# Later strides of the dense attention, splits spread over a step, and two jobs moved to ScalarE

## What was changed

The place of the first woven job goes from 24 to 36. GpSimd no longer casts the w_out blocks from the fourth on: ScalarE does, one block in each of its steps 2 to 14, behind `nonlinear` at place 12. GpSimd's split of w_in stays at the start of a step, and its split of w_out goes to place 12. ScalarE instead of GpSimd normalizes both halves of the first woven job, head by head. Copies of the results go from place 0 to place 3, the preparation on VectorE for the next phase from place 8 to 14, and `sum_x2(0)` on GpSimd one step later.

```diff
--- before.py
+++ after.py
@@ -20,7 +20,7 @@
 EARLY = 3
 
 CAST = 2
-FIRST_PLACE, STRIDE = 24, 36
+FIRST_PLACE, STRIDE = 36, 36
 MASKED = -3.0e38
 
 
@@ -608,9 +608,6 @@
 
             def split_w_out(f):
                 raw = w_raw[:, w_slot(f), 1, :]
-                if f >= EARLY:
-                    pool.wait_ge(w_out_loaded[w_slot(f)], 16 * w_turn(f))
-                    nc.gpsimd.tensor_copy(wout_hi(f), raw).then_inc(w_hi_out, 1)
                 pool.wait_ge(w_hi_out, f + 1)
                 nc.gpsimd.tensor_tensor(wout_lo(f), raw, wout_hi(f).bitcast(F32), ALU.subtract).then_inc(w_out_ready, 1)
 
@@ -674,17 +671,17 @@
             split_w_in(2)
             for mm in range(M0):
                 for f in range(NF):
-                    if mm == 0 and f + EARLY < NF:
-                        split_w_in(f + EARLY)
-                    if mm == 0 and f + CAST < NF:
-                        split_w_out(f + CAST)
                     for pos in range(24 * (NF * mm + f), 24 * (NF * mm + f + 1)):
+                        if pos % 24 == 0 and mm == 0 and f + EARLY < NF:
+                            split_w_in(f + EARLY)
+                        if pos % 24 == 12 and mm == 0 and f + CAST < NF:
+                            split_w_out(f + CAST)
                         for half in range(2):
                             n = job_at(pos - 22 - 10 * half)
-                            if there(n):
+                            if there(n) and n > FIRST:
                                 normalize(n, half)
                     if mm == M0 - 1:
-                        if f == 10:
+                        if f == 11:
                             sum_x2(0)
                         if f == 12:
                             sum_rows(0)
@@ -1026,6 +1023,13 @@
                                      bias=exp_bias[:, n % 2, h:h + 1], accum_out=total[:, n % 2, h:h + 1]
                                      ).then_inc(exp_done, 1)
 
+            def normalize(n, half):
+                act.wait_ge(inv_ready, 2 * nth(n) - 1 + half)
+                for h in range(4 * half, 4 * half + 4):
+                    last = nc.scalar.activation(probs[:, n % 2, h, :], probs[:, n % 2, h, :], ACT.Copy,
+                                                scale=inv_total[:, n % 2, h:h + 1])
+                last.then_inc(probs_ready, 1)
+
             def copy_x_hi(n):
                 act.wait_ge(attended, nth(n))
                 x = bank_x[:, 0:HP * QT].rearrange("p (k t) -> p k t", k=HP)
@@ -1208,16 +1212,21 @@
             for h in range(4, 8):
                 exp(FIRST, h)
             split_w_out_hi(2)
+            normalize(FIRST, 0)
             act.wait_ge(table_loaded, 1)
             for mm in range(M0):
                 for f in range(2 if mm == 0 else 0, NF):
                     step = NF * mm + f
-                    if f == LAG and mm:
-                        copy_result(mm - 1, 0)
-                        copy_result(mm - 1, 2)
                     for place in range(24):
+                        if step == 2 and place == 22:
+                            normalize(FIRST, 1)
+                        if place == 3 and f == LAG and mm:
+                            copy_result(mm - 1, 0)
+                            copy_result(mm - 1, 2)
                         if place == 12:
                             nonlinear(mm, f)
+                            if mm == 0 and f + 1 < NF:
+                                split_w_out_hi(f + 1)
                         attention_at(24 * step + place)
                         if place == 0:
                             split_g_hi((step - 1) // NF, (step - 1) % NF)
@@ -1360,14 +1369,14 @@
                     copy_pT(n - 1, 0)
                 for hp, late in enumerate((6, 8, 13, 16)):
                     n = job_at(place - late)
-                    if there(n):
+                    if there(n) and n > FIRST:
                         mask_and_max(n, hp)
                 n = job_at(place - 18)
                 if there(n - 1):
                     copy_pT(n - 1, 1)
                 for half in range(2):
                     n = job_at(place - 20 - 10 * half)
-                    if there(n):
+                    if there(n) and (half or n > FIRST):
                         invert(n, half)
 
             def gate(mm, f):
@@ -1529,12 +1538,13 @@
                 for f in range(2 if mm == 0 else 0, NF):
                     step = NF * mm + f
                     for place in range(24):
-                        if place == 0 and f == LAG and mm:
+                        if place == 3 and f == LAG and mm:
                             copy_result(mm - 1, 1)
                             copy_result(mm - 1, 3)
                         attention_at(24 * step + place)
                         if place == 8:
                             split_g_lo((step - 1) // NF, (step - 1) % NF)
+                        if place == 14:
                             if mm == M0 - 1:
                                 if f in X2_STEPS:
                                     split_x2_lo(0, X2_STEPS[f])
```

## The program it belongs to

```python
# attention, chunk 32, left context 16, right context 8, 8 memory keys
for c in range(nc):
    l_start, r_end = max(0, c * 32 - 16), min(S, c * 32 + 32 + 8)
    k_full = concatenate([mem_k, k[:, :, l_start:r_end]], axis=2)
    v_full = concatenate([mem_v, v[:, :, l_start:r_end]], axis=2)
    scores = scale * matmul(q_c, k_full.transpose(0, 1, 3, 2))
    a = exp(scores - max(scores)); a = a / (sum(a) + 1e-09)
    out[:, :, c * 32:c * 32 + 32] = matmul(a, v_full)
x = out.transpose(0, 2, 1, 3).reshape(B * S, H * D)
# first layer
r = maximum(x @ w_in, 0.0); x = (s * (r * r) + b) @ w_out
# second layer
h = x @ w_in2; out = (h * (1.0 / (1.0 + exp(-1.702 * h)))) @ w_out2
```

## Where the time went without the edit

| what | before |
|---|---|
| time, median of 3 runs | 1155.91 us (1155.61 to 1156.03) |
| the profiled execution's own time | 1156.27 us |
| its span in the trace | 1154.4 us |
| TensorE matmul busy | 1135.4 us, 98% |
| VectorE, ScalarE, GpSimd busy | 858.3 (74%), 611.6 (53%), 422.4 us (37%) |
| TensorE busy from 30 to 62 us | 24.44 of 32 us |
| granted TensorE clock, 50 to 56 us | 0.50 in each slice of 2 us |
| granted TensorE clock, 56 to 58 us, and 62 to 1154 us | 0.82, and 1.00 |
| TensorE busy, 112 to 122 and 152 to 162 us | 8.95 and 8.95 of 10 us |
| TensorE busy, 320 to 325 us | 3.64 of 5 us |
| GpSimd busy, 62 to 122 us | 49.95 of 60 us |

### One profiled run, no edit

The page is one execution under the profiler, slowest core; times in us unless marked ns, Lnnn a source line. Parts: engine busy times, 40 slices in busy tenths (PEclk is TensorE's granted clock), DMA queues, the critical chain, the costliest instruction groups (busy, mean ns, idle before and its releaser), DMA issues.

```text
span 1154.4 us, 18184 instructions
## 1 busy us (share of the span) xinstructions
PE 1135.4 (98%) x6314; PEld 977.1 (85%) x6314; DVE 858.3 (74%) x1694; ACT 611.6 (53%) x1369; POOL 422.4 (37%) x379
## 2 busy tenths in 40 slices
PE   8799999999999999999999999999999999999998
PEld 5698989999988888888888888888888888888887
DVE  6577665666688888958889687979578887677663
ACT  5466666666644444744457454447444465444352
POOL 3778422222254463034550244620245511344300
PEclk9899999999999999999999999999999999999999
DMA  8776434455323422425224234224243233312231
GB/s 153 149 167 163 100 94 89 92 155 124 83 69 101 142 73 74 147 71 176 77 74 135 83 108 146 73 73 146 73 147 96 87 112 108 98 62 62 72 119 64
DMA packets 188658, 122.30 MB, mean 106 GB/s; under 512 B 107671, under 2 KB 160407, under 8 KB 188567
## 3 DMA queue, kind: packets, MB, share of 16 engines
q1 hardware_dynamic: 187344, 120.91, 37.7%
q10 hardware_dynamic: 1223, 0.23, 0.1%
HBM read 104.60 MB, written 16.52 MB: 105 GB/s over the span
## 4 chain that ended last, share of the span: by engine, by line
PE 92%; POOL 2%; DVE 2%; ACT 1%; DMA 1%; issue 1%; SPq 1%; ACTq 0%; DVEq 0%; POOLq 0%
PE psum L915 32%; PE psum L873 23%; PE psum L875 22%; PE psum L849 7%; PE psum L788 2%; PE psum L811 2%; PE psum L801 2%; PE psum L779 1%; PE psum L778 1%; POOL weights L615 1%; DMA arena_raw<-in_mem_k_dram 1%; PE psum L717 1%; DMA result<-in_moe_w_in_dram 0%; POOL weights L607 0%; ACT weights L1116 0%
## 5 line engine op out<-in xcount | busy, mean ns | idle before, releaser
L915 PE MATMUL psum<-weights 128*128 128x512 f32 (+1 forms) x1680 | 419.4, 385 | 0.2 <-ACT ffn L1060 0.2
L915 PEld LDWEIGHTS psum<-weights 128*128 128x128 f32 x1680 | 315.1, 188 | 59.2 <-ACT ffn L1060 0.5
L1421 DVE TENSOR_TENSOR arena_raw<-psum,arena_raw 128x512 f32<-128x512 f32 (+1 forms) x200 | 135.2, 676 | 99.9 <-PE psum L915 97.4
L875 PE MATMUL psum<-g_hi,weights 128*128 128x384 f32 (+1 forms) x640 | 181.4, 361 | 0.0
L627 POOL TENSOR_TENSOR arena_raw<-arena_raw 128x256 f32<-128x256 f32 x40 | 33.6, 840 | 385.2 <-DMA arena_raw<-in_moe_w_in_dram 229.2
L875 PEld LDWEIGHTS psum<-g_hi,weights 128*128 128x128 f32 x640 | 115.1, 188 | 9.7
L849 PE MATMUL psum<-arena,weights 128*128 128x384 f32 x576 | 121.9, 348 | 0.0
L658 POOL TENSOR_TENSOR arena_raw<-arena_raw,ffn 96x512 f32<-96x512 f32 x56 | 65.9, 1178 | 148.2 <-DVE ffn L1335 148.2
L620 POOL TENSOR_TENSOR weights<-arena_raw,weights 128x512 fp32r<-128x512 f32 x60 | 86.3, 1452 | 89.1 <-ACT weights L1091 89.0
L873 PE MATMUL psum<-weights,g_hi 128*128 128x512 f32 x384 | 118.2, 389 | 0.0
L875 PE MATMUL psum<-g_lo,weights 128*128 128x384 f32 (+1 forms) x320 | 113.4, 354 | 0.0
(11 more groups left out here) (124 smaller groups left out, 1969.6 us busy)
## 6 DMA issues: line engine op xcount, KB each, us to landing
arena_raw<-in_moe_w_out_dram SPq DMA_DIRECT2D x160, 256.0 KB, 4.0
arena_raw<-in_moe_w_in_dram SPq DMA_DIRECT2D x80, 256.0 KB, 3.1
arena_raw<-in_k_dram SPq DMA_DIRECT2D x31, 240.0 KB
arena_raw<-in_v_dram SPq DMA_DIRECT2D x30, 240.0 KB
arena_raw<-x_scratch SPq DMA_DIRECT2D x3, 2048.0 KB, 10.1
arena_raw<-in_q_dram SPq DMA_DIRECT2D x31, 192.0 KB
out_dram<-result SPq DMA_DIRECT2D x5, 1024.0 KB, 5.1
result<-in_moe_w_in_dram SPq DMA_DIRECT2D x16, 256.0 KB, 4.1
```

The source lines that it names most:

```text
L875: last = nc.tensor.matmul(acc[c][:, 0:n], w[:, piece], g, start=start, stop=stop)
L915: last = nc.tensor.matmul(bank_of[bank][:, 0:width(i)], w[:, k * P:(k + 1) * P], x[:, k, :], start=(k + t == 0), stop=(k == 1 and t == 2))
L1421: return nc.vector.tensor_tensor(to[:, 0:w], bank_of[bank][:, 0:w], other[:, 0:w], ALU.add)
```

## Timing with the edit

Run time went up by 1.3%.

The changed kernel takes 1170.47 us (median of 4 runs, 1167.42 to 1173.14) against 1155.85 us (1155.61 to 1156.03): the ratio is 1.0126, with an interval of 1.0095 to 1.0156. It is slower by 14.6 us. The profiled execution took 1173.14 us, its span is 1171.3 us. The runs spread more than before, and with the clock: 1167.42 us at a mean granted clock of 0.996, 1173.14 us at 0.990. One execution of a kernel timed further down, of 3988.79 us where its ten others took 1154.45 to 1157.22 us, is left out of its comparison.

The account below looks back on a forecast made before the run. TensorE, busy 98% of the span, was taken to bound the kernel. 1155.9 us less 6.8 us of gains plus 15 us of loss from GpSimd waiting for ScalarE's casts gave 1164 us, range 1155 to 1173 us.

Parts of the forecast that it names:

- a loss: GpSimd's w_out split waits for ScalarE's later cast, with the normalizing behind it: TensorE stalls, 15 us with remainders.
- gains: Idle time and half clock removed in the woven steps, at the start, at 115 us and behind VectorE's work: 6.8 us.
- three long waits of 3.1 us: TensorE stalls for every other job before the w_out blocks end, its second half at place 20: 9.4 us in all.
- three short ones of 1.7 us: TensorE stalls for the jobs between, with 15 places but a w_in split in the path: 5.1 us in all.
- a lower clock at the start: Clock of 0.50 from 50 to 56 us before the change; it may still fall after it, behind a new gap.
- The start: First two waits for GpSimd's normalizing, with the half clock from 50 to 56 us: 3.5 us gained despite a new gap.
- The gap ahead of the scores: At the start, ScalarE normalizes the first job before it may read the second step's result: new gap, some 4 us.
- The wait of 1 us at 115 us: TensorE's wait for GpSimd's normalizing at 115 us: about 1 us gained.
- The copies and the sums: Waits of TensorE behind VectorE's copies, and the sums for the next phase: 2.3 us gained.

## Looking back

### Why the prediction was right

The forecast was 1164 us, slower than before, in a range of 1155 to 1173 us. The kernel took 1170.5 us: right in direction and cause, 6.5 us short in size. Of these, 3.5 us are a loss put too low (15 us forecast, 18.5 us measured) and 3 us are gains put too high (6.8 us forecast, 3.9 us measured).

**The main cause.** GpSimd's low part of a w_out block waits for a cast that ScalarE makes only one step later, behind the nonlinear that itself needs TensorE's newest product, and the normalizing of the attention, which TensorE needs, stands behind that wait in GpSimd's program. With the casts put back on GpSimd and all else as changed, the kernel took 1151.5 us instead of 1170.5 us: the coupling costs 18.5 to 19 us (the lower figure with each kernel compared with the kernel before in its own job, where that took 1155.4 and 1155.9 us). With the coupling alone in the kernel before it took 1176.2 us, where moving GpSimd's splits in the same way without the coupling gave 1153.3 us. With the casts left on ScalarE but one step earlier it took 1151.8 us, so neither the engine nor ScalarE's added 0.6 us a step is the cost.

**The size of the waits.** The forecast had three long waits of 3.1 us and three short ones of 1.7 us, 14.5 us in all, worked out from a chain of nonlinear, cast, low part and normalizing against the matmuls that TensorE has left. The trace shows three of 3.0 us and three of 1.3 us, 13.0 us. The account of what stands in that chain holds: with GpSimd's split moved from place 12 to place 23, behind the half that TensorE wants first, the lag was still there and the waits fell to 1.3 us in sum; with the cast at place 0, ahead of the nonlinear, none was left.

**The term that was missing.** The sum left out what the waits do to TensorE's clock. Behind each wait of 3.0 us the granted clock fell to 0.50, 1.2 GHz instead of 2.4. From 62 to 142 us it was 0.89 on average; in the kernel before, and with the casts on GpSimd, it was 1.00. Over the span TensorE was idle 7.8 us more than before, and busy 9.1 us more for the same matmuls. The prediction saw a lower clock at the start, but not behind the waits that it forecast itself. With the casts as the only difference, the spans of the two profiled executions are 21.5 us apart (1171.3 and 1149.8 us; the changed kernel's is the slowest of its four runs): TensorE is idle for 13.6 us more, 12.4 us of it between 62 and 142 us, and busy for 7.9 us more with the same number of matmuls, which fits the lower clock.

**The gains.** Forecast: 6.8 us. Measured, as all parts but the coupling: 3.9 us. Three terms went into it:

- The start, forecast at 3.5 us. TensorE's idle time from 30 to 62 us fell from 7.6 to 3.6 us (2.3 us without the coupling), and the mean clock rose from 0.89 to 0.95, though it still fell to 0.51 at 48 us. By the trace, the start gave no less than forecast; no run has it by itself. The gap ahead of the scores was forecast as new, with some 4 us; it is 2.9 us, and the kernel before already waits 2.1 us at that place. Normalizing the first job on ScalarE is worth 3.0 to 3.6 us with the later strides: with GpSimd doing it again, the time went from 1151.5 to 1155.2 us.
- The wait of 1 us at 115 us. It went, by spreading the splits: alone in the kernel before, that gave 1153.3 us against 1156.0 us.
- The copies and the sums, forecast at 2.3 us. Moving the result copies took 1.1 us of waiting away and gave 1154.5 us alone; with the rest of the change in place, without the coupling, their place no longer mattered (1150.9 against 1151.5 us). The sums went the other way. In the kernel before, VectorE's split of g already stood beside the first of two GpSimd sums and took 2.37 us instead of some 0.6 us. In the changed kernel it came up while GpSimd was still normalizing, with the sum right behind, and took 4.25 us. TensorE waited 4.1 us for a copy behind it, where the kernel before waits 1.4 us, and the clock fell to 0.53 behind this wait. The prediction counted a gain there, and it was a loss: the term of 2.3 us is the one of the gains that failed.

**What a better version does.** The same change with the casts on GpSimd, the sums held back until the last job but one is copied, the first normalizing behind the next job's copies, and the high parts of the last four steps behind the nonlinear took 1144.0 us, 1.0% less than the kernel before.

**What stays open.** The later strides were not run alone. Two single parts, the spread of the splits (1153.3 us) and the later copies (1154.5 us, both against 1156.0 us before), gain 2.7 and 1.5 us, together about as much as all parts without the coupling (3.9 us). ScalarE's normalizing is worth 3.0 to 3.6 us on top, so the later strides and the later sums together seem to cost some 3 us. That is arithmetic across runs and not a measurement. The traces show where such a loss can lie: from 300 to 350 us TensorE is idle for 4.4 us at a mean clock of 0.93 in the kernel without the coupling, against 2.2 us at 1.00 in the kernel before. Whether the strides or the step by which the first sum was put off brought this about is not shown.

### What to carry to other kernels

Before a piece of work moves to another engine, write down at which point of the other engine's program it is done, and what stands behind the wait for it on the engine it left. A wait costs nothing there only if no work that the bound engine wants soon stands behind it; a cast one step earlier, or the split behind the urgent work, removed it here (1151.8 and 1153.6 us against 1170.5 us). And a forecast wait of TensorE of about 3 us is to be priced with the clock that it can take along: between the profiled executions with and without the coupling, 13.6 us were idle time and 7.9 us the same matmuls at a lower clock.

### What the runs showed of the hardware

- One VectorE operation with two SBUF inputs took 4.25 us instead of 0.61 us, beside three GpSimd instructions in a row (1.0, 1.0 and 2.25 us) without a gap. It did not get in between them, and ended 0.4 us after the third, where GpSimd paused for 0.1 us ahead of a sum that needs the result. A copy from PSUM at the same place took its usual 0.56 us.
- In the changed kernel the granted clock fell to 0.50 behind each of three waits of 3.0 us, to 0.51 behind one of 2.9 us and to 0.53 behind one of 4.1 us, and stayed at 1.00 behind each of three waits of 1.3 us. In between it was not certain: two kernels, the one with the sums held back and the one that also normalizes the first half later, have the same wait of 2.7 us, which ends at about 332 us; behind it the first shows 0.57 from 332 to 336 us and the second 1.00. In the kernel that normalizes the first half later, which closes most of the gap at 44 us (0.4 us left of 2.2 us), the mean clock over the profiled span was 1.00 where the kernel before has 0.997.
- The runs of one kernel spread by their clock: the changed kernel's by 5.7 us (0.990 to 0.996), the 1144.0 us version's by 0.6 us.
